# A linear-attention and two-MLP kernel: from 384-token to 512-token blocks, with inputs sent transposed and y produced transposed

## What was changed

The program is written anew around four tiles to a block (`TPB = 4`, `N = 512`), one tile of each of the four sequences, so that there are 6 blocks and 96 steps in each MLP, and every MLP matmul has 512 columns, a whole PSUM bank. The loops are unrolled. The inputs are laid out ahead of the launch: `tt` holds r and k transposed by tile, `nat` holds r, k (padded) and v (padded), and the weights are sent in the order in which they are staged. So no tile of r or k is transposed on the chip. `attend` makes y transposed, feature by token, out of matmuls whose weights are 32 columns wide and whose output lies in one of four groups of 32 partitions; the rows of the first weight are reordered to suit (`feature_order`), and the transposes of y are gone. The u term goes onto the diagonal of the scores, written by ScalarE, and `copy_predicated` lays the masked scores over the rest. In the second MLP, `second2` has the same form as `second1` (weights of the MLP stationary, output transposed), and the polynomial of tanh, which was one VectorE instruction, becomes one on ScalarE (`shifted`) and one on GpSimd (`square_poly`).

```diff
-TPB = 3
-N = P * TPB
+TPB = 4
+N = TPB * P
+BLOCKS = TILES // TPB
+STEPS = BLOCKS * FT
 LAG = 3
...
-                if stage == 0:
-                    for a in range(PAIRS):
-                        mm = pe.transpose(pc[:, P * a:P * a + P], kd[:, 2 * a:2 * a + 2, :]..., ident)
-                    for a in range(PAIRS):
-                        mm = pe.transpose(pb[:, P * a:P * a + P], r_dec[:, 2 * a:2 * a + 2, :]..., ident)
-                if stage == 1:
-                    for a in range(PAIRS):
-                        for g, dst in enumerate((pa, pc)):
-                            mm = pe.matmul(dst[:, P * a:P * a + P], k_T[rows, a, :], r_T[t0 % 2][rows, a, :], ...)
-                if stage == 2:
-                    for a in range(PAIRS):
-                        pe.matmul(pb[:, 2 * D * a:2 * D * a + 2 * D], r_T[t0 % 2][:, a, :], state[:, a, :], ...)
-                    for a in range(PAIRS):
-                        mm = pe.matmul(pc[...], kd[...], vv[...], start=True, stop=True)
-                    for h in range(H):
-                        mm = pe.matmul(pb[:, D * h:D * h + D], scores[:, h, :], vv[:, h, :], ...)
-                if stage == 3:
-                    for c in range(KC):
-                        mm = pe.transpose(pa[:, P * c:P * c + P], y_nat[:, P * c:P * c + P], ident)
+            def score(T):
+                for a in range(PAIRS):
+                    for g in range(2):
+                        rows = slice(HP * g, HP * g + HP)
+                        mm = pe.matmul(dst[:, 512 * g + P * a:512 * g + P * a + P], kT[rows, a, :], rT[rows, a, :],
+                                       start=True, stop=True)
+            def attend(T):
+                if T >= TPB:
+                    pe.wait_ge(s_state, T - 3)
+                    for a in range(PAIRS):
+                        for part in range(3):
+                            c, quad = divmod(3 * a + part, 4)
+                            pe.matmul(dst[32 * quad:32 * quad + 32, P * c:P * c + P],
+                                      st[:, a, 32 * part:32 * part + 32], rT[:, a, :],
+                                      start=not opened[quad], stop=False, skip_group_check=True)
+                            opened[quad] = True
+                pe.wait_ge(s_scm, T + 1)
...
+                for turn in range(4):
+                    for quad in range(4):
+                        a, c, at, head = turns[quad][turn]
+                        mm = pe.matmul(dst[32 * quad:32 * quad + 32, P * c:P * c + P], v[:, a, at:at + 32],
+                                       sco[:, head, a, :], start=not opened[quad], stop=(turn == 3),
+                                       skip_group_check=True)
+                        opened[quad] = True
+                if T < LAST_KV:
+                    pe.wait_ge(s_kd, T + 1)
+                    for a in range(PAIRS):
+                        mm = pe.matmul(sc_ps(T)[:, VW * a:VW * a + VW], k_of(T)[:, P * a:P * a + P], v[:, a, :],
+                                       start=True, stop=True)
...
             def second2(b, m0):
-                for j in range(TPB):
-                    gh, gl = g_h[:, m0 % 4, ts], g_l[:, m0 % 4, ts]
-                    pe.matmul(dst, gh, wout_h[:, f, :], start=(f == 0), stop=False)
-                    pe.matmul(dst, gh, wout_l[:, f, :], start=False, stop=False)
-                    mm = pe.matmul(dst, gl, wout_h[:, f, :], start=False, stop=(f == FT - 1))
+                for c in range(KC):
+                    mm = product3(acc[c], wout_h[:, f, cs], wout_l[:, f, cs],
+                                  g_h[:, m % 4, :], g_l[:, m % 4, :], f == 0, f == FT - 1)
...
-                dve.scalar_tensor_tensor(out=ratio[m0 % 2], in0=sq[m0 % 2], scalar=C3_OVER_C5, in1=sq[m0 % 2],
-                                         op0=ALU.add, op1=ALU.mult).then_inc(s_pp, 1)
+                act.activation(ratio[m % 2], sq[m % 2], ACT.Copy, bias=C3_OVER_C5).then_inc(s_qq, 1)
+                pool.tensor_tensor(ratio[m % 2], ratio[m % 2], sq[m % 2], ALU.mult).then_inc(s_pp, 1)
...
+            def diagonal(T):
+                for h in range(H):
+                    ins = act.activation(scores[T % 2][:, h % 2, h // 2, :], ident, ACT.Copy,
+                                         scale=c_sum[T % 2][:, h:h + 1])
+            def mask(T):
+                dve.copy_predicated(scores[T % 2]..., causal..., sc_ps(T)...).then_inc(s_scm, 1)
...
+            score(0)
+            score(1)
+            attend(0)
+            score(2)
+            attend(1)
+            score(3)
+            attend(2)
+            stay_warm(8)
+            attend(3)
+            stay_warm(12)
+            for m in range(LAG):
+                first1(m)
+            for i in range(BLOCKS):
+                for n in range(FT):
+                    m = FT * i + n
+                    if m + LAG < STEPS:
+                        first1(m + LAG)
+                    else:
+                        first2(m + LAG - STEPS)
+                    if scores_at(i, n) is not None:
+                        score(scores_at(i, n))
+                    if y_at(i, n) is not None:
+                        attend(y_at(i, n))
+                    second1(m)
```

More of the change, by code:

```diff
@@ L110, in build @@
[L110 to L117, removed]
@@ L130, in build @@
[L130 to L141, removed]
@@ L175, in build, with __init__, take @@
[L175 to L179, removed]
+        class Carver:
+            def __init__(self, space, at, end):
+                self.space, self.at, self.end = space, at, end
+            def take(self, words):
+                self.at += words
+                assert self.at <= self.end
+                return self.space[:, self.at - words:self.at]
@@ new lines, in build @@
+        c_sum = [late.take(H) for _ in range(2)]
+        dec_tt = own.take(TTW)
+        pow_r = dec_tt[:, 0:PAIRS * P].rearrange("p (a t) -> p a t", a=PAIRS)
+        pow_k = dec_tt[:, PAIRS * P:TTW].rearrange("p (a t) -> p a t", a=PAIRS)
+        dec_k = own.take(C).rearrange("p (h d) -> p h d", h=H)
+        u_all = own.take(C)
+        ident = own.take(P)
+        state = [own.take(PAIRS * 2 * D).rearrange("p (a e) -> p a e", a=PAIRS) for _ in range(B)]
+        scores = [own.take(H * P).rearrange("p (g a t) -> p g a t", g=2, a=PAIRS) for _ in range(2)]
@@ new lines, in build @@
+        late2 = Carver(area, 0, AREA)
+        stage2 = [late2.take(UW) for _ in range(3)]
+        sq = [late2.take(N) for _ in range(2)]
+        ratio = [late2.take(N) for _ in range(2)]
+        tanh = [late2.take(N) for _ in range(2)]
+        STAGE1_AT = [0, 0, 1, 2, 3, 0, 1, 2]
+        stage1 = [x2_flat[:, s * UW:(s + 1) * UW] for s in range(4)]
+        acc01 = ctx.enter_context(nc.psum_tensor("acc01", [P, 2 * 512], F32))
+        acc2 = ctx.enter_context(nc.psum_tensor("acc2", [P, 512], F32))
@@ L189, in unit_parts @@
+        def unit_parts(n):
             q = n // 2
             if n % 2 == 0:
[L191 to L201, removed]
@@ L283, in _ @@
+            load_unit1(0)
+            load_nat(2)
+            load_tt(2)
+            load_nat(3)
+            load_tt(3)
+            load_unit1(1)
+            load_tile(4)
+            sp.wait_ge(s_kv, TPB)
+            load_unit1(2)
+            load_unit1(3)
+            load_unit1(4)
+            load_tile(5)
+            load_unit1(5)
+            load_unit1(6)
+            load_unit1(7)
+            for T in range(6, TILES):
+                load_tile(T)
             sp.wait_ge(s_xl, TILES)
-            sp.wait_ge(s_xh, TILES)
@@ L422, in _ @@
-            for n in range(SLOTS - PEELED):
-                lo2(LAST, n + PEELED)
+            pool.wait_ge(s_u, 16)
+            products(0)
+            pool.wait_ge(s_tab, 1)
+            decay_k(0)
+            products(1)
+            decay_k(1)
+            split_lo(0, 0)
+            for T in range(2, TPB):
+                products(T)
+                decay_k(T)
+            split_lo(0, 1)
+            products(TPB)
+            for m in range(LAG):
+                lo1(m)
+            for i in range(BLOCKS):
+                for n in range(FT):
+                    m = FT * i + n
+                    T = prepare_at(i, n)
+                    if T is not None:
+                        decay_k(T)
+                    if i == 0 and n == 0:
+                        decay_k(TPB)
+                    T = products_at(i, n)
+                    if T is not None:
+                        products(T)
+                    if m + LAG < STEPS:
+                        lo1(m + LAG)
+                    if i == BLOCKS - 1 and SPLIT2_AT.get(n) in LO_POOL[1]:
+                        split_lo(1, SPLIT2_AT[n])
+                    if m + LAG >= STEPS:
+                        square_poly(m + LAG - STEPS)
+                        if m + LAG > STEPS:
+                            lo2(m + LAG - STEPS - 1)
@@ new lines, in _, with step2 @@
+            diagonal(3)
+            x_high(2)
```

(104 more changed lines are left out.)

1116 lines of the change are left out of this document (425 added, 691 removed).

## The program it belongs to

```python
# r, k, v: (4, 8, 768, 48)   w, u: (8, 48)   w_in: (384, 2048)   w_out: (2048, 384), two of each
for t in range(S):
    cur = np.einsum('bhd,bhe->bhde', u[None] * kt, vt)
    y[:, :, t] = np.einsum('bhd,bhde->bhe', rt, state + cur)
    state = w[None, :, :, None] * state + np.einsum('bhd,bhe->bhde', kt, vt)
x = y.transpose(0, 2, 1, 3).reshape(B * S, H * D)     # 3072 tokens x 384
h = x @ w_in;  r = np.maximum(h, 0.0);  x = (r * r) @ w_out        # first MLP
h = x @ w_in2; g = h - np.tanh(h);      out = g @ w_out2           # second MLP
```

## The kernel as it stood

| what | value |
|---|---|
| time, median of 3 | 1000.71 us (999.56 to 1003.57) |
| span of the profiled execution | 998.4 us |
| PE (matmul) busy | 971.2 us, 97% of the span |
| PEld (weight load) busy | 947.5 us, 95% |
| DVE, ACT, POOL busy | 647.0, 389.3, 405.3 us (65%, 39%, 41%) |
| granted TensorE clock | full in every slice but 30 to 50 us (0.91) |
| first MLP matmul | starts at 39.3 us |
| TensorE idle, 0 to 50 us | 7.9 us (50 less 26.5 and 15.6 busy) |
| TensorE idle, 550 to 600 us | 4.6 us |
| TensorE idle, 980 to 998.4 us | 5.2 us |
| one step of the second MLP, start to start | 3.18 us |
| DVE in the second MLP, mean of one 384-column instruction | 351 (compare), 952 (polynomial), 551 (times ratio), 591 (pick), 558 (subtract) ns |
| ACT, one 384-column instruction | 475 ns from PSUM, 526 ns from SBUF; 128x512 from PSUM 591 ns |
| POOL g_l, 128x384 | 1015 to 1032 ns |
| four attention transposes, start to start of what follows | 0.44 us |
| DMA moved | 31.5 MB; 75,937 of 86,251 packets under 512 bytes |

### Profiler output for the unedited kernel

How to read it: one execution, slowest core, us unless ns; L and a number is a source line. 1 busy time by engine, 2 the same in 40 slices (tenths; PEclk the granted TensorE clock), 3 DMA queues, 4 the chain that set the end, 5 groups by cost and what they waited for, 6 DMA issues and landing times.

```text
span 998.4 us, 17710 instructions
## 1 busy us (share of the span) xinstructions
PE 971.2 (97%) x6120; PEld 947.5 (95%) x6120; DVE 647.0 (65%) x1136; ACT 389.3 (39%) x790; POOL 405.3 (41%) x398
## 2 busy tenths in 40 slices
PE   8899999999999999999999999999999999999997
PEld 7799999999999999999999889999999999999997
DVE  5954444444444444444446679998999889998886
ACT  4321211211221212112113366665666566666654
POOL 5754453443544444435434553332333233333332
PEclk9999999999999999999999999999999999999999
DMA  8511112021111111120121300000000000000000
GB/s 235 137 25 25 25 25 48 3 48 25 24 25 26 25 24 25 24 48 2 25 83 45 127 1 1 25 1 25 0 24 0 25 0 17 7 9 17 9 17 25
DMA packets 86251, 32.43 MB, mean 32 GB/s; under 512 B 75937, under 2 KB 83106, under 8 KB 86178
## 3 DMA queue, kind: packets, MB, share of 16 engines
q1 hardware_dynamic: 86178, 31.47, 12.3%
HBM read 26.74 MB, written 4.72 MB: 32 GB/s over the span
## 4 chain that ended last, share of the span: by engine, by line
PE 50%; issue 39%; POOL 6%; DVE 2%; POOLq 0%; ACT 0%; DVEq 0%; ACTq 0%
PE bank L634 13%; PE bank L636 12%; PE bank L635 12%; PE bank L709 4%; POOL g_l L409 4%; PE bank L692 2%; PE bank L705 2%; PE bank L701 2%; POOL wout_l L367 1%; PE bank L673 1%; PE bank L679 1%; POOL g_l L359 1%; PE bank L715 1%; DVE win_l L922 1%; POOL wout_l L417 0%
## 5 line engine op out<-in xcount | busy, mean ns | idle before, releaser
L634 PE MATMUL bank<-x_h,win_h 128*128 128x384 f32 x768 | 258.0, 336 | 7.4 <-DVE g_f L910 4.5
L636 PE MATMUL bank<-x_h,win_l 128*128 128x384 f32 x768 | 257.6, 335 | 0.0
L635 PE MATMUL bank<-x_l,win_h 128*128 128x384 f32 x768 | 257.2, 335 | 0.0
L409 POOL TENSOR_TENSOR g_l<-g_f,g_h 128x384 fp32r<-128x384 f32 x128 | 129.9, 1015 | 280.9 <-ACT g_h L513 280.9
L475 ACT ACTIVATE g_h<-g_f 128x384 fp32r<-128x384 f32 x128 | 67.2, 525 | 425.7 <-DVE g_f L910 425.7
L359 POOL TENSOR_TENSOR g_l<-g_f,g_h 128x384 fp32r<-128x384 f32 x128 | 132.0, 1032 | 245.9 <-ACT g_h L475 238.7
L908 DVE TENSOR_SCALAR g_f<-bank 128x384 f32<-128x384 f32 x128 | 71.3, 557 | 201.3 <-PE bank L636 199.3
L634 PEld LDWEIGHTS bank<-x_h,win_h 128*128 128x128 f32 x768 | 144.6, 188 | 9.4 <-DVE g_f L910 6.4
L635 PEld LDWEIGHTS bank<-x_l,win_h 128*128 128x128 f32 x768 | 144.7, 188 | 0.0
L636 PEld LDWEIGHTS bank<-x_h,win_l 128*128 128x128 f32 x768 | 144.7, 188 | 0.0
L967 DVE SCALAR_TENSOR_TENSOR area<-area 128x384 f32<-128x384 f32 x128 | 121.9, 952 | 35.1 <-ACT area L494 32.6
(11 more groups left out here) (99 smaller groups left out, 1396.7 us busy)
## 6 DMA issues: line engine op xcount, KB each, us to landing
out<-area SPq DMA_DIRECT2D x24, 192.0 KB, 1.9
x2T<-in_r SPq DMA_DIRECT2D x23, 192.0 KB, 2.8
x2T<-in_k SPq DMA_DIRECT2D x23, 192.0 KB, 3.4
x2T<-in_v SPq DMA_DIRECT2D x23, 192.0 KB, 3.5
x2T<-in_moe_w_in SPq DMA_DIRECT2D x4, 768.0 KB, 6.5
x2T<-in_moe_w_out SPq DMA_DIRECT2D x4, 768.0 KB, 6.0
area<-in_moe_w_in SPq DMA_DIRECT2D x4, 768.0 KB, 4.3
area<-in_moe_w_out SPq DMA_DIRECT2D x4, 768.0 KB, 4.5
```

What stands on the lines that cost most here:

```text
L409: pool.tensor_tensor(g_l[:, m0 % 4, :], g_f[:, m0 % 2, :], g_h[:, m0 % 4, :].bitcast(F32), ALU.subtract).then_inc(s_gl2, 1)
L634: pe.matmul(dst, wh, xh, start=first, stop=False)
L635: pe.matmul(dst, wh, xl, start=False, stop=False)
L636: return pe.matmul(dst, wl, xh, start=False, stop=last)
```

## A guess before measuring

TensorE was taken to bound the kernel. From 998 us, 24 for MLP matmuls, 26 for attention and 13 for start and stalls came off, giving about 936 us, 908 to 962 eight times in ten.

## On the chip

Faster: a run takes 6.3% less time than it did.

| | time, median | ratio to the kernel before (95% interval) |
|---|---|---|
| before | 1001.56 us (999.56 to 1003.57, 4 runs) | |
| after | 938.62 us (937.0 to 939.48, 4 runs) | 0.9374 (0.9356 to 0.9392) |

The account below looks back on a forecast made before the run.

Parts of the forecast that it names:

- The two terms on TensorE's work: On TensorE: fixed cost paid by fewer MLP matmuls, 24 us gained; attention without transposes and with cheaper narrow products, 26 us.
- the term for start and waits: First MLP matmul starts about where it did, stalls at the turn between the MLPs halve: perhaps 13 us gained.
- TensorE bounds the kernel: Second MLP: TensorE is busy 98.1 of 100 us, VectorE next with 88.8, so TensorE's time is what counts.
- The MLP matmuls, 24 us: Both MLPs: same columns, 0.012 us per matmul paid less often; 0.226 us for 512 columns; 806 us becomes 782.
- The attention, 26 us: Tiles between MLP matmuls: transposes go, 32-column products at 0.05 us; 21 tiles in 122 us become 20 in 96.
- Off the path, the tanh loop fits in the step: Second MLP: VectorE about 2.7 us, ScalarE 3.1 and the ratio-to-g_h loop 3.6, all within a 4.07 us step.
- The way to end slower: 32-column matmuls without overlap, 8.1 us a tile, and tanh loop 4.3 us a step: about 1024 us; slower 0.04.

Follow-up runs that it names:

- all the mended orders together: Changed kernel with early bank copy, reordered start, spread ScalarE copies, earlier fifth-tile decay, 6 idle matmuls not 12: 909.93 us, ratio to the kernel before 0.9082.

## Review

### Why the prediction was right

The time was forecast at 936 us and came at 938.6 (the sum was made from the span, 998 us, and the span came at 935.2). The two terms on TensorE's work had their mechanisms right. But one of them was too small by 21 us, the term for start and waits was wrong by 20 us the other way, and the two cancelled: that the forecast came so close is luck; that the kernel got faster is not. The main cause of the gain is that TensorE, busy for 97% of the span before, spends 47.4 us less on attention and 22.7 us less on the MLP matmuls; 6.7 us are given back in the start and in waits.

- **TensorE bounds the kernel: right.** Work added to it showed in full. In the kernel before, issuing the transposes twice cost 24.7 us for 231 of them, 0.107 each, and leaving out 420 narrow instructions gained 47.4 us, 0.113 each.
- **The MLP matmuls, 24 us: right, 22.7 measured.** The forecast held that beside its columns each matmul pays a fixed 0.012 us. Measured by themselves they take 0.120 us with 256 columns, 0.174 with 384 and 0.2275 with 512, 13 to 14 ns over the columns at the upper clock (2.4 GHz, granted clock 1.00). So 1152 fewer matmuls with the same columns save time, and splitting every 512-column matmul in two made the kernel 36 us slower. Of the 22.7, 12.1 are this interval. The other 10.6 are small extras beside it, 21.3 us before and 10.7 after: 2.3 of the 10.6 lie beside pieces of attention, of which there are fewer, and 8 are a few ns a matmul that no run explains. The forecast left out about 10 us on both sides (806 and 782 us against 816.0 and 793.3 measured), so its difference held.
- **The attention, 26 us: right kind, too small; 47.4 measured.** This is the term of the sum that was mis-sized. The forecast put the 32-column products at 0.05 us an instruction, by the scores on half the rows (0.068). They took 0.028 to 0.031, which is 23 us less over 20 tiles, and four of the 20 tiles need no state update, 3 us less, so a tile costs 3.5 us and not 4.8. The old tiles cost 118 us and not 122. Measured by themselves they take 0.029 us when neighbours go round four column groups (32 columns of the array each), 0.056 round two, and 0.098 with twelve matmuls in a row to one: the groups work at the same time, four of them and not two. Putting the masked products in order of group, with nothing else changed, made the kernel 29 us slower. The old narrow products had paid 0.11 us at 48 columns as at 128.
- **Start and waits, 13 us gained: wrong; 6.7 us lost.** The forecast had the first MLP matmul where it was and the waits halved, and no row stood behind either. The first MLP matmul came at 45.2 us and not 39.3, because the engines' orders let each of the four first tiles hold the next back. Reordering VectorE's decays and GpSimd's weight split brought it to 38.3 us and the kernel to 932.0. Up to 3 of the 5.9 us may be clock, since unchanged starts of the kernel before also came at 42.0 and 42.3 us. And waits and slow clock took 22.5 us in place of 21.7. Five of them, 2.0 us each, were VectorE copying a finished bank behind a step of tanh work. With that copy first the kernel took 921.4 us, 17 less (13.7 less between the two profiled executions, of which 13.2 are these waits and slow clock).
- **Off the path, the tanh loop fits in the step: right.** Between block ends TensorE runs without waits in the second MLP. With the polynomial back on VectorE the kernel took 959.7 us, but with the copy first as well 927.6, so sharing out the polynomial is worth 21 us only as long as a late VectorE holds the output bank, and 5 to 6 us without that. The price put on that instruction before it was run on VectorE again, 1.25 us for 512 columns, was wrong too: it takes 0.69 us and was long before (1.09 us median for 384) because GpSimd was at work at the same time. VectorE's four instructions of a step took 3.0 us and not the 2.7 forecast.
- **The way to end slower: not met.** It needed no overlap among 32-column products and a tanh loop over the step; the first is refuted by 0.03 us an instruction, the second by TensorE's steady steps without waits.

With all the mended orders together the kernel takes 909.9 us, 9.2% under the kernel before. What stays open is why the MLP matmuls have smaller extras after the change (8 us), and how much of the later start is clock.

### What to carry to other kernels

Where TensorE is the bound, count matmuls as well as columns, and give small products with few output features to the four column groups in turn: 0.03 us against 0.11. Price such overlap from a run of the shape itself: the nearest row of the trace, the scores on half the rows of the array at 0.068 us, was over twice the 0.03 that the 32-column products took. After a change of block size look at each block's end and at the start for an engine whose order makes TensorE wait, as VectorE did with the copy of a finished bank behind other work. Edits of the order, with six fewer idle matmuls, were worth 29 us here, nearly half as much as the change.

### What the hardware showed that I had not expected

- TensorE's granted clock fell after a 2.0 us wait in two of five like cases, to half, for 3.4 us each (600 to 603.4 us: 0.50, then 1.00). It also fell while TensorE never stood still: over the stretch of 48 matmuls of 64 columns it was 0.75, over 96 float32 instructions of 48 columns 0.74, and with 128 columns at 0.111 us each 1.00.
- VectorE's polynomial, with both inputs in SBUF, was held until the end of a GpSimd instruction already at work: 0.56 us for 384 columns without one, 1.09 at the median behind GpSimd's g_l, ending 0.41 us after it. Even the compare with one input (L820) took 0.43 us or, begun under g_l, 1.5, ending 0.28 us after it. The instructions that read PSUM (L822, L831) took 0.69 us either way.
- Twelve matmuls in a row to one column group still came to 0.098 us an instruction, with 0.109 as the median: the floor of 0.11 us isn't the width of the weights.
